# Order of the front of a spectral filter with two feed-forward stages: chunks 0 to 2, the store of batch 0's spectrum, and the norm of tile 0

**Trace summary.** How to read it: one execution, slowest core, us unless ns; L and a number is a source line. 1 busy time by engine, 2 the same in 40 slices (tenths; PEclk the granted TensorE clock), 3 DMA queues, 4 the chain that set the end, 5 groups by cost and what they waited for, 6 DMA issues and landing times.

```text
span 1291.4 us, 20490 instructions
## 1 busy us (share of the span) xinstructions
PE 1254.6 (97%) x7268; PEld 1220.7 (95%) x7268; DVE 685.8 (53%) x1161; ACT 564.6 (44%) x1122; POOL 165.7 (13%) x167
## 2 busy tenths in 40 slices
PE   8976899999999999999999999999999999999998
PEld 5644899999999999999999999999999999999998
DVE  3647345545445544445554366555655555555555
ACT  4625333433333334333344355455554555555544
POOL 5636111110111110111101030000000000000000
PEclk7978899999999999999999999999999999999999
DMA  8470600000000000000001000000000000000000
GB/s 234 136 202 11 177 14 13 13 13 2 10 12 12 12 12 0 12 12 12 0 14 51 1 1 13 13 13 13 12 12 12 12 12 12 12 12 12 4 9 24
DMA packets 20583, 37.91 MB, mean 29 GB/s; under 512 B 2240, under 2 KB 16192, under 8 KB 20288
## 3 DMA queue, kind: packets, MB, share of 16 engines
q1 hardware_dynamic: 20544, 37.40, 10.2%
HBM read 24.94 MB, written 12.45 MB: 29 GB/s over the span
## 4 chain that ended last, share of the span: by engine, by line
PE 89%; POOL 4%; issue 3%; DMA 2%; DVE 1%; ACT 1%; SPq 0%; POOLq 0%; ACTq 0%
PE bank L378 29%; PE bank L379 29%; PE bank L380 29%; POOL spec L877 2%; PE bank L365 2%; DMA by_j<-w_b 1%; POOL f L870 1%; DMA z_ring<-by_j 1%; POOL gate_lo L882 1%; PE bank L344 1%; DMA f<-filt 0%; PE bank L333 0%; PE bank L354 0%; PE bank L374 0%; PE bank L375 0%
## 5 line engine op out<-in xcount | busy, mean ns | idle before, releaser
L755 DVE TENSOR_TENSOR h<-bank,act 128x376 f32<-128x376 f32 x192 | 104.5, 545 | 307.4 <-PE bank L380 299.6
L793 DVE SCALAR_TENSOR_TENSOR h<-act,sc 128x376 f32<-128x376 f32 x256 | 159.5, 623 | 188.5 <-ACT act L621 184.5
L571 ACT ACTIVATE act<-bank 128x376 f32<-128x376 f32 x192 | 93.1, 485 | 374.6 <-PE bank L380 374.5
L621 ACT ACTIVATE act<-bank 128x376 f32<-128x376 f32 x256 | 124.1, 485 | 223.7 <-PE bank L380 223.6
L379 PE MATMUL bank<-h_lo,out_hi 128*128 128x376 f32 x512 | 171.4, 335 | 0.0
L380 PE MATMUL bank<-h_hi,out_lo 128*128 128x376 f32 x512 | 171.3, 335 | 0.0
L378 PE MATMUL bank<-xn_hi,in_hi 128*128 128x376 f32 x512 | 171.1, 334 | 0.2 <-issue 0.2
L378 PE MATMUL bank<-h_hi,out_hi 128*128 128x376 f32 x512 | 171.2, 334 | 0.0
L379 PE MATMUL bank<-xn_lo,in_hi 128*128 128x376 f32 x512 | 171.0, 334 | 0.0
L380 PE MATMUL bank<-xn_hi,in_lo 128*128 128x376 f32 x512 | 170.3, 333 | 0.0
L799 DVE SCALAR_TENSOR_TENSOR h_lo<-h,bi,h_hi 128x376 fp32r<-128x376 f32 x256 | 157.7, 616 | 0.2 <-ACT h_hi L630 0.2
(11 more groups left out here) (79 smaller groups left out, 2078.6 us busy)
## 6 DMA issues: line engine op xcount, KB each, us to landing
x_ring<-x SPq DMA_DIRECT2D x16, 384.0 KB, 5.6
by_j<-w_b SPq DMA_DIRECT2D x4, 1536.0 KB, 13.0
z_ring<-by_j SPq DMA_DIRECT2D x32, 192.0 KB, 2.9
out<-staged SPq DMA_DIRECT2D x32, 188.0 KB, 1.9
f<-filt SPq DMA_DIRECT2D x8, 384.0 KB, 7.8
in_raw<-w_in SPq DMA_DIRECT2D x1, 2048.0 KB, 7.9
out_raw<-w_out SPq DMA_DIRECT2D x1, 2048.0 KB, 8.3
gate_raw<-w_gate SPq DMA_DIRECT2D x1, 1536.0 KB, 13.0
```

The lines of the kernel that those rows point to most:

```text
L571: nc.scalar.activation(act[:, c % 2], bank[2 * (c % 2)][:, 0:TILE], ACT.Silu).then_inc(silu_done, 1)
L621: nc.scalar.activation(act[:, c % 2], bank[c % 4][:, 0:TILE], ACT.Relu).then_inc(relu_done, 1)
L755: nc.vector.tensor_tensor(h[:, c % 2], bank[2 * (c % 2) + 1][:, 0:TILE], act[:, c % 2], ALU.mult).then_inc(hmul_done, 1)
L793: nc.vector.scalar_tensor_tensor(out=h[:, c % 2], in0=act[:, c % 2], scalar=sc2[:], in1=act[:, c % 2], op0=ALU.mult, op1=ALU.mult).then_in ...
```

**Old kernel.**

| what | value |
|---|---|
| time, median of 3 runs | 1290.36 us (1289.22 to 1291.53) |
| profiled execution, own time | 1293.23 us |
| profiled execution, span | 1291.4 us |
| TensorE busy in the span | 1254.6 us (97%) |
| VectorE, ScalarE, GpSimd busy | 685.8 (53%), 564.6 (44%), 165.7 us (13%) |
| TensorE busy from 70 to 80 us | 1.78 of 10 us |
| TensorE busy from 110 to 120 us | 1.43 of 10 us |
| TensorE busy from 140 to 160 us | 14.09 of 20 us |

**Task.**

```python
def _attn_ref(x, filt_r, filt_i):                  # x: 2 x 3008 x 256, filt: 1505 x 256
    X = np.fft.rfft(x, axis=1)
    F = (filt_r + 1j * filt_i)[None, :, :]
    return np.fft.irfft(X * F, n=x.shape[1], axis=1)

def _moe_ref(x, w_gate, w_val, w_out, rms_g):      # 6016 tokens, 256 -> 1536 -> 256
    rms = np.sqrt(np.mean(x * x, axis=-1, keepdims=True) + 1e-06)
    xn = x / rms * rms_g
    g = xn @ w_gate
    silu = g * (1.0 / (1.0 + np.exp(-g)))
    return silu * (xn @ w_val) @ w_out

def _moe2_ref(x, w_in, w_out, s, b):               # 256 -> 2048 -> 256
    r = np.maximum(x @ w_in, 0.0)
    return (s * (r * r) + b) @ w_out

def reference(...):
    x = _attn_ref(...).reshape(6016, 256)
    return _moe2_ref(_moe_ref(x, ...), ...)
```

**Modification.** The front is put in another order. Steps 1 of chunks 0 and 1 come before step 2 of chunk 0, and step 1 of chunk 2 before its first step 3; the tables are loaded in two parts, step 1's and the signs first. The inputs of chunks 12 and 13 are queued earlier, the store of batch 0's spectrum is cut into its first 16 rows (those of tiles 0 and 1) and the other 48, and each z load is put ahead of a far part. The squares of tile 0 go under chunk 12, their split under chunk 13, its norm under chunk 14; step 3 of chunk 14 now stands behind the first gate product. The weights of the down projection are loaded and split within the chunks, and the ring of inputs lies where the normalised tiles lie later. The core of the diff, in the order of the kernel's engines:

```diff
-TB1, TB2, TB3, TB4, TB5 = 96, 224, 352, 480, 504
+TB1, TB2, TB3, TB4 = 96, 120, 376, 504
+NEAR = 16
...
+    tab[:NR, TB1:TB2] = conj
+    tab[:, TB2:TB3] = np.concatenate([step2, step2]).reshape(P, -1)
+    tab[:, TB3:] = step3
...
-        tabs = at("tabs", [P, TB5], F32, OFF_Y + 21 * KB)
-        x_ring = at("x_ring", [P, XRING, PAIRS, P], F32, OFF_W1 + 48 * KB)
+        tabs = at("tabs", [P, TB4], F32, OFF_Y + 21 * KB)
         w_fft = [at("w_b0", [P, NJ, DIM], F32, OFF_W1 + 24 * KB), at("w_b1", [P, NJ, DIM], F32, OFF_IN2)]
         z_ring = at("z_ring", [XROWS, 2, R4, DIM], F32, OFF_O2 + 8 * KB)
-        warm = at("warm", [P, 512], F32, OFF_T)
+        warm = at("warm", [P, 512], F32, OFF_O2 + 4 * KB)
...
-        xn_hi = at("xn_hi", [P, 2, HALVES, TILE], F32R, o); o += 4 * TB
-        xn_lo = at("xn_lo", [P, 2, HALVES, TILE], F32R, o); o += 4 * TB
+        x_ring = at("x_ring", [P, XRING, PAIRS, P], F32, o)
+        xn_hi = at("xn_hi", [P, 2, HALVES, TILE], F32R, o)
+        xn_lo = at("xn_lo", [P, 2, HALVES, TILE], F32R, o + 4 * TB); o += 12 * KB
...
-            def store_w(b):
-                sp.wait_ge(w_done, 2 * CHUNKS * (b + 1))
-                for c in range(2):
-                    sp.dma_start(by_j[c, :, b * NR:(b + 1) * NR].rearrange("j r d -> r j d"),
-                                 w_fft[b][c * NR:(c + 1) * NR]).then_inc(w_stored[b], 16)
+            def store_w(b, c, r0, r1, done):
+                sp.dma_start(by_j[c, :, b * NR + r0:b * NR + r1].rearrange("j r d -> r j d"),
+                             w_fft[b][c * NR + r0:c * NR + r1]).then_inc(done, 16)
...
             load_x(0)
-            sp.dma_start(tabs[:], tab).then_inc(tab_in, 16)
+            sp.dma_start(tabs[:, 0:TB2], tab[:, 0:TB2]).then_inc(tab1_in, 16)
             load_f(0)
             load_x(1)
+            sp.dma_start(tabs[:, TB2:], tab[:, TB2:]).then_inc(tab2_in, 16)
             load_f(1)
             load_x(2)
             load_f(2)
             load_f(3)
             load_x(3)
             sp.dma_start(gate_raw[:], w_gate.rearrange("(h p) f -> p h f", p=P)).then_inc(gate_in, 16)
+            load_x(4)
             load_f(4)
-            load_x(4)
+            load_x(5)
             load_f(5)
-            load_x(5)
+            sp.dma_start(down_raw[:].rearrange("p (c d) -> p c d", c=C1),
+                         w_out.rearrange("(c p) d -> p c d", p=P)).then_inc(w1d_in, 16)
+            load_x(6)
             load_f(6)
-            load_x(6)
+            load_x(7)
             load_f(7)
-            load_x(7)
             sp.dma_start(s4m[:], step4).then_inc(consts_in, 16)
             with nc.allow_non_contiguous_dma(reason="256 gains, once"):
                 sp.dma_start(gain[:], rms_g.rearrange("(h p) -> p h", p=P)).then_inc(consts_in, 16)
             sp.dma_start(sc2[:], scale2.rearrange("(a b) -> a b", a=1).to_broadcast([P, 1])).then_inc(consts_in, 16)
             sp.dma_start(bi2[:], bias2.rearrange("(a b) -> a b", a=1).to_broadcast([P, 1])).then_inc(consts_in, 16)
-            sp.dma_start(down_raw[:].rearrange("p (c d) -> p c d", c=C1),
-                         w_out.rearrange("(c p) d -> p c d", p=P)).then_inc(w1d_in, 16)
-            for q in range(8, 12):
+            for q in range(8, 13):
                 load_x(q)
-            store_w(0)
-            load_x(12)
+            sp.wait_ge(w_done, 2 * CHUNKS)
+            for c in range(2):
+                store_w(0, c, 0, NEAR, w_near)
             load_x(13)
+            sp.wait_ge(w_near, 32)
+            load_z(0, 0)
+            store_w(0, 0, NEAR, NR, w_stored[0])
+            load_z(1, 1)
+            store_w(0, 1, NEAR, NR, w_stored[0])
+            load_x(14)
+            load_x(15)
             sp.wait_ge(w_stored[0], 32)
-            load_z(0, 0)
-            load_z(1, 1)
-            load_x(14)
             sp.dma_start(val_raw[:], w_val.rearrange("(h p) f -> p h f", p=P)).then_inc(val_in, 16)
-            load_x(15)
-            store_w(1)
+            sp.wait_ge(w_done, 4 * CHUNKS)
+            for c in range(2):
+                store_w(1, c, 0, NR, w_stored[1])
             sp.wait_ge(w_stored[1], 32)
...
                     pe.wait_ge(var_done, t)
+                    if is0(t, 1):
+                        pe.wait_ge(w_done, 2 * ALL)
...
-            pe.wait_ge(tab_in, 16)
+            pe.wait_ge(tab1_in, 16)
             pe.wait_ge(pad_set, 1)
-            step1(0, 0)
-            step1(0, 1)
-            for q in range(ALL):
+            for q in range(2):
+                step1(q, 0)
+                step1(q, 1)
+            pe.wait_ge(tab2_in, 16)
+            step2(0)
+            step2(1)
+            step1(2, 0)
+            step1(2, 1)
+            step3(0, 0)
+            step2(2)
+            step3(0, 1)
+            step3(1, 0)
+            step1(3, 0)
+            step1(3, 1)
+            step3(1, 1)
+            for q in range(3, ALL - 1):
                 step2(q)
                 if q == 12:
+                    step4(0, 0, 1)
+                step3(q - 1, 0)
+                step1(q + 1, 0)
+                step1(q + 1, 1)
+                if q == 13:
+                    sums(0)
+                step3(q - 1, 1)
+                if q == 11:
                     pe.wait_ge(consts_in, 64)
                     step4(0, 0, 0)
-                if q:
-                    step3(q - 1, 0)
-                if q + 1 < ALL:
-                    step1(q + 1, 0)
-                    step1(q + 1, 1)
-                if q:
-                    step3(q - 1, 1)
-                if q == 12:
-                    step4(0, 0, 1)
-                if q == 14:
-                    sums(0)
+            step2(ALL - 1)
             pe.wait_ge(var_done, 1)
             step4(1, 1, 0)
             gate_val(0, 0, 0)
+            step3(ALL - 2, 0)
+            step3(ALL - 2, 1)
+            step4(1, 1, 1)
+            gate_val(0, 0, 1)
             step3(ALL - 1, 0)
-            gate_val(0, 0, 1)
             step3(ALL - 1, 1)
-            step4(1, 1, 1)
-            pe.wait_ge(w_done, 2 * ALL)
...
-            def f_copy(n):
-
+            def f_real(n):
                 a.wait_ge(f_in[n], 16)
                 nc.scalar.copy(f_tiles[n][NR:P, 0], f_tiles[n][0:NR, 0])
+
+            def f_imag(n):
                 a.wait_ge(f_signed, n + 1)
                 nc.scalar.activation(f_tiles[n][NR:P, 1], f_tiles[n][0:NR, 1], ACT.Copy, scale=-1.0).then_inc(f_full, 1)
...
                     a.wait_ge(w1d_in, 16)
-                    a.wait_ge(s1_mm, 2 * ALL)
...
-            f_copy(0)
-            u_out(0, 0)
-            u_out(0, 1)
-            f_copy(1)
-            for q in range(ALL):
-                if q:
-                    w_out_copy(q - 1, 0)
-                if q + 1 < ALL:
-                    u_out(q + 1, 0)
-                    u_out(q + 1, 1)
-                if q:
-                    w_out_copy(q - 1, 1)
-                if q + 2 < CHUNKS:
-                    f_copy(q + 2)
-                elif q < 10:
-                    w1_high(2 * (q - 6))
-                    w1_high(2 * (q - 6) + 1)
-                elif 12 <= q < 15:
-                    w1_high(2 * q - 16)
-                    w1_high(2 * q - 15)
-                elif q == 15:
-                    for i in range(4):
-                        w1d_high(i)
...
-            a.wait_ge(ones_set, 1)
-            root(0)
-            xn_high(0, 0)
+            def square_high():
+                a.wait_ge(ones_done, 1)
+                a.wait_ge(ss_done, 1)
+                nc.scalar.copy(ss_hi[:], sq[:, 0]).then_inc(ssh_done, 1)
...
+            u_out(0, 0)
+            u_out(0, 1)
+            f_real(0)
+            u_out(1, 0)
+            u_out(1, 1)
+            f_imag(0)
+            f_real(1)
+            f_imag(1)
+            u_out(2, 0)
+            u_out(2, 1)
+            w_out_copy(0, 0)
+            f_real(2)
+            f_imag(2)
+            w_out_copy(0, 1)
+            w_out_copy(1, 0)
+            u_out(3, 0)
+            u_out(3, 1)
+            w_out_copy(1, 1)
+            f_real(3)
+            f_imag(3)
+            for q in range(3, ALL - 1):
+                if q == 14:
+                    root(0)
+                    w1_high(8)
+                    w1_high(9)
+                w_out_copy(q - 1, 0)
+                if q == 13:
+                    square_high()
+                u_out(q + 1, 0)
+                u_out(q + 1, 1)
+                if q == 14:
+                    a.wait_ge(s1_mm, 2 * ALL)
+                    xn_high(0, 0)
+                w_out_copy(q - 1, 1)
+                if q + 1 < CHUNKS:
+                    f_real(q + 1)
+                    f_imag(q + 1)
+                if 4 <= q < 4 + PIECES1D:
+                    w1d_high(q - 4)
+                if 6 <= q < 10:
+                    w1_high(2 * (q - 6))
+                    w1_high(2 * (q - 6) + 1)
+                if q == 12:
+                    a.wait_ge(ones_set, 1)
```

(106 more changed lines are left out.)

**After the run.** Faster: a run takes 0.76% less time than it did.

| | before | after |
|---|---|---|
| time, median | 1290.41 us | 1281.61 us (1279.48 to 1282.59) |
| ratio to before | 1 | 0.9924 [0.9912, 0.9936] |
| profiled execution, own time | 1293.23 us | 1282.06 us |
| profiled execution, span | 1291.4 us | 1280.1 us |
| start of batch 0's store | 60.46 us | 63.04 us |

What follows compares the result with a forecast made beforehand. TensorE, busy 97% of the span, was taken to bound the kernel, so only its front gaps counted. Store 12.6 - 3, norm 7 and start 4 gave 20.6 us less, forecast 1270 us, range 1263 to 1279.

Steps and rivals of the forecast that it cites:

- the store's term: Front, batch 0's store: chunks 12 and 13 moved ahead gain 12.6 us, less 3 us for chunk 14 and late gate values.
- the start's: Start: two first stages before step 2 cover the 3.01 us gap and part of the low clock; capped at about 4 us.
- That TensorE's gaps in the front bound the kernel: Whole kernel: TensorE is busy 97% of the span and waits for almost nothing behind the front, so only front losses count.
- The norm, 7 us: Wait for normalised tile 0: earlier squares and inverse under chunks 14 and 15 gain 11 us, less 4 us for VectorE's inverse and late values.
- its rival of 1295 us: Front: small stores slow transfers, chunk 14 and gate values come some 15 us late each, clock falls; slower was given 0.02.
- That nothing changes behind the front, and that the end hangs on the last copy: Behind the front: batch 1's store and the z behind it hang on the last copy, whose shift, 20.6 us, is the end's.

**Why the forecast had the direction right and the size wrong.**

The measured gain is 8.8 us (1290.41 to 1281.61), and its cause is the new order of the norm of tile 0 and of the splits of weights around it. With that order alone, start and store as before, the kernel took 1282.77 us, 8.1 us less than before; the store's new order alone took 1292.07 us (ratio 1.000 [0.9989, 1.001]); and with the start alone put back the time was 1280.28 us. The forecast of 1270 us summed 9.6 us for the store, 7 us for the norm and 4 us for the start. The two steps that failed are the store's term (some 3 us in place of 9.6) and the start's (nothing in place of 4).

**That TensorE's gaps in the front bound the kernel: right.** The start of the second store moved 10.5 us (126.33 to 115.78), and the profiled span 11.3 us. Removing one more gap of the front, the 8.4 us wait for z of tile 2, gave another 8.4 us by the medians, about 7 by the ratios.

**The norm, 7 us (the 9.5 us wait for the normalised tile and the low clock behind it, less 4 us): right in mechanism, and in size within the noise of the 8.1 us measured.** The chain of waits of the kernel before shows why its gap was so long:

```profile
102.68 0.99 POOL ss_lo L899
103.72 0.44 PE bank L374
...
108.62 1.75 ACT down_hi L541 x4
110.39 1.28 ACT L582
111.68 0.53 ACT rms L582
112.23 2.51 DVE rms L733
...
117.57 0.95 DVE xn_lo L746
```

The sums are in PSUM at 104.3. The root (L582) comes at 111.68 only: ScalarE has two copies of chunk 14's spectrum ahead of it (until 108.6, not shown), then splits down weights (L541, 1.75 us) and loads its table for the root (L582, 1.28 us). Only then come the reciprocal (2.51 us, L733) and, at 117.57, the low part that the gate waits for. Meanwhile TensorE's queue held nothing ahead of the gate. After, VectorE's timeline has:

```profile
96.70 0.55 DVE L778 TENSOR_SCALAR rms<-bank 128x376 f32<-128x376 f32 x1 [7.88 <-PE bank L384]
98.83 2.50 DVE L782 RECIPROCAL rms<-rms 128x376 f32<-128x376 f32 x1 [1.58 <-ACT rms L580]
...
104.23 0.94 DVE L795 TENSOR_TENSOR xn_lo<-y,xn_hi 128x752 fp32r<-128x752 f32 x1
```

1.6 us lie between the variance (L778) and the reciprocal (L782), for the table is loaded two chunks earlier and the down weights are split within the chunks. The 2.50 us stand under matmuls of chunks 14 and 15. The gate's 9.49 us wait is gone, and its matmuls run at the full clock. The sums themselves came 7.9 us earlier (96.1 us in place of 104.0), although chunk 14's input, which stands ahead of them, was 6.5 us late. What the earlier squares, the table, the down weights' place and the later steps 3 are each worth was not measured.

**The store, 12.6 us gained and 3 us given back: wrong, and the largest error.** The forecast took the wait for chunk 12's input and the low clock behind it as won, and charged 3 us for chunk 14 and the gate values behind it. Alone, the new order gives nothing; beside the new norm some 3 us remain (1284.93 us with the old store and 1281.61 with the new one; with the old start, 1282.77 and 1280.28). The wait of TensorE went from chunk 12's input (9.06 us) to chunk 14's (6.53 us), with a stretch at the low clock behind either. The accounting, from the start of the store: before, chunk 12's input was wanted 11.3 us later (71.78) and came after 20.4 us (80.84). After, chunk 14's was wanted 22.6 us later (85.65) and came after 29.1 us (92.18). So two chunks of work bought 11.3 us, and the arrival moved by 8.7 us. Of these, about 6.8 us are an estimate from the bytes: the store, chunk 13, z of two tiles and chunk 14 itself are 4.72 MB in place of 3.54, at before's 3.54 MB in 20.4 us. The other 2 us are most likely the first parts of the store, though no run shows it: in the stretch with them 119 GB/s were moved where the undivided store had 212, and the queue stood still behind them until 8.9 us after their issue. The forecast named the added bytes but put no sum of them beside the deadline. The Trainium skill says in "DMA: Bandwidth & Descriptors", section "Queues, rings and completion order", that an engine takes the descriptors of a queue in the order of its ring; the trace agrees, as chunk 14's input, issued at 80.51 behind the far parts of the store, came 11.6 us later, at 92.1, when those parts had landed (by 90.4).

Nor was the place in the queue the whole of it. With the inputs of chunks 14 and 15 ahead of the far parts the wait for them was gone, and the time the same (1281.31 us): ScalarE then waited 7.71 us for the gate values, ahead of a copy that TensorE needed. Those values overwrite the store's source and are not issued before the store ends, whatever its inner order. The forecast named both, the late input and the late values, and in its rival of 1295 us even gave them 15 us each, but in its own sum it counted them within 3 us. The same wait explains why the store's order alone gave nothing: there the split of the gate values stands at chunk 12, ScalarE stood 16.65 us at it until 95.25, and TensorE waited 7.14 us for chunk 14's input and then 4.54 us for the copy behind that split. The new norm puts the split two chunks later, where ScalarE waited 0.28 us for the values (99.08 us). With the earlier inputs, the split of the gate values behind the last copies, and steps 3 ahead of the gates, the kernel took 1273.9 us; which of these gave it was not separated.

**The start, 4 us (two first stages ahead of the first step 2 cover its 3.01 us wait and part of the low clock): wrong.** Chunk 3 began 2.2 us earlier (25.06 for 27.23), as forecast in part. But filter 6, behind the 1.5 MB of the down weights, landed only at 39.0. The change also moved GpSimd's signs of the filters one chunk ahead, so that the sign of filter 6 now stands ahead of the sums of chunk 4, and TensorE waits 3.12 us for these and works a chunk at the low clock. In the same way the sign of filter 2 holds the sums of chunk 0, and TensorE waits 2.37 us at 17.60, with the low clock until 24 us. The first store started 2.6 us later than before. With the down weights behind the last filter the kernel took 1275.31 us, 5 to 6 us less; that the down weights' place costs the start its gain is shown by this. That the signs' place does too is read from the traces alone: no run puts the signs back by themselves. The forecast left the moved weights and the signs' new place out of the sum, though it had said that transfers and signs cap the term. With the start put back the time was 1.3 us less beside the new store (1280.28 for 1281.61 us) and 2.2 us less beside the old one (1282.77 for 1284.93), neither clear of noise. The moment of the first store varies as much: 60.75 to 64.14 us in five profiles with the new start. With the gate weights late as well, chunks 3 to 7 ran without a wait, but chunk 8's input came 3.94 us late in their place (1277.6 us).

**That nothing changes behind the front, and that the end hangs on the last copy: right for this pair, wrong as a law.** The list of waits in the forecast left out the one for z of tile 2, 5.9 us before and 8.4 us after. What was held of the end was true since z of tile 2 was issued behind the second store. That tile lies in batch 0 and needs nothing of that store: with z of tiles 2 and 3 ahead of it the kernel took 1273.18 us, and the wait was gone. Together with the late down weights it took 1266.31 us, ratio 0.9809 [0.979, 0.9827]. In that version the second store, started another 8.8 us earlier (100.89 for 109.64), brought nothing more (1267.13 us).

Open: what the signs' new place costs by itself; what the parts of the norm's new order are each worth; and whether a first part of the store with more partitions, not tried here, would keep the rate.

**What to carry to other kernels.**

A wait for a transfer that is reordered away comes back at the next thing in that queue with a deadline, so follow every later transfer (here chunk 14's input, then the gate values) to its own user before counting the gap as won, and count the weights that are moved in between. Look for transfers whose source has been ready long but which stand behind an unrelated wait in program order: z of two tiles, issued ahead of a store that they do not need, was worth 7 to 8 us, nearly as much as the whole change. The same holds within an engine's queue: a sign that waits for a far filter held the sums of a near chunk (3.12 us). A serial chain on the small engines (sums, root, reciprocal, low part) is hidden best where the matmuls of other work still remain; keep table loads and bulk splits out of its queue.

**What the runs showed of the hardware that I had not expected.**

- With two stores of 16 partitions each, in rows of 1 KB, in flight, the DMA engines were busy 0.81 of the time but moved 119 GB/s; with stores of the same rows from 64 partitions they moved 212 GB/s at a share of 0.96. An input of a chunk lies partly in the first stretch; without it, from 65 to 66 us, it was 99 GB/s at 0.85.
- A gap of 6.5 us brought the granted clock down to its lower level (1.2 GHz), and the step behind it took 3.73 us in place of 1.92; behind a gap of 3.12 us the same was seen (3.57 us for the same step), while behind those of 0.7 us the matmuls ran at the full clock. Between them it went either way: a pair of step 3 took 1.65 us, at the low clock, behind a gap of 2.37 us in the kernel after, and 0.91 us, at the full one, behind a gap of 2.60 us in the kernel with late down weights. So the 3.12 us wait for a sum at 41.8 us cost about as much again at the low clock.
- The landing of the first transfers differs between runs of the same order: the first step 2 waited 3.01 and 4.52 us in two kernels with the same start, and 5.55 and 5.56 us in two with nearly that start (the tables are loaded in two parts). A term of 2 to 3 us at the start can't be told from one profile.
